# Attention with two MLPs on one core: the scores of 512 keys wait for the maximum of the fourth block back instead of the third

**Trace summary.** How to read it: one execution, slowest core, us unless ns; L and a number is a source line. 1 busy time by engine, 2 the same in 40 slices (tenths; PEclk the granted TensorE clock), 3 DMA queues, 4 the chain that set the end, 5 groups by cost and what they waited for, 6 DMA issues and landing times.

```text
span 822.6 us, 14937 instructions
## 1 busy us (share of the span) xinstructions
PE 805.1 (98%) x4716; PEld 743.2 (90%) x4716; DVE 539.8 (66%) x1224; ACT 374.5 (46%) x853; POOL 289.1 (35%) x304
## 2 busy tenths in 40 slices
PE   5999999999999999999999999999999999999998
PEld 4888888888899999999999999999998888888886
DVE  6799999988699843443443343344446888888872
ACT  6799999998611211211211111111116566666643
POOL 5888889999665210010020002000446211111100
PEclk9999999999999999999999999999999999999999
DMA  7667667765355300010010030000131333333341
GB/s 175 157 157 171 173 169 174 175 154 140 98 167 146 85 0 1 1 39 1 1 39 1 1 64 1 1 1 1 51 128 52 114 111 143 133 129 128 128 141 51
DMA packets 63852, 74.06 MB, mean 90 GB/s; under 512 B 25856, under 2 KB 46976, under 8 KB 63808
## 3 DMA queue, kind: packets, MB, share of 16 engines
q1 hardware_dynamic: 63808, 73.48, 32.3%
HBM read 59.61 MB, written 13.84 MB: 89 GB/s over the span
## 4 chain that ended last, share of the span: by engine, by line
PE 86%; POOL 9%; issue 1%; DMA 1%; DVE 1%; ACT 1%; SPq 0%; POOLq 0%; DVEq 0%
PE bank L1146 24%; PE bank L1211 16%; PE bank L1252 11%; PE bank L1274 8%; PE bank L1215 8%; PE bank L1128 5%; PE bank L1104 4%; PE bank L1277 4%; PE bank L1091 3%; PE bank L1087 3%; POOL k_ll L540 2%; POOL q_hl L543 2%; POOL v_hl L555 1%; PE bank L1090 1%; POOL k_hh L538 1%
## 5 line engine op out<-in xcount | busy, mean ns | idle before, releaser
L731 ACT ACTIVATE slope_h<-bank 128x384 f32<-128x384 f32 x96 | 47.3, 492 | 316.9 <-PE bank L1146 275.5
L967 DVE TENSOR_TENSOR g<-bank,slope_h 128x384 f32<-128x384 f32 x96 | 53.4, 556 | 188.5 <-ACT slope_h L731 188.4
L1211 PE MATMUL bank<-gh,wouth 128*128 128x384 f32 x384 | 128.4, 334 | 0.6 <-DVE xT L979 0.6
L1146 PE MATMUL bank<-xh,winh 128*128 128x384 f32 x384 | 128.5, 335 | 0.4 <-POOL winl L608 0.4
L1211 PE MATMUL bank<-gh,woutl 128*128 128x384 f32 x384 | 128.3, 334 | 0.0
L1146 PE MATMUL bank<-xh,winl 128*128 128x384 f32 x384 | 128.3, 334 | 0.0
L1146 PE MATMUL bank<-xl,winh 128*128 128x384 f32 x384 | 128.3, 334 | 0.0
L673 ACT ACTIVATE sc<-sc,negmax 128x128 f32<-128x128 f32 (+4 forms) x160 | 95.9, 599 | 9.2 <-DVE negmax L876 7.4
L564 POOL TENSOR_TENSOR xT<-xT,xl 128x384 f32<-128x384 f32 x20 | 21.6, 1108 | 208.3 <-DMA xl<-rinv_scratch 208.3
L876 DVE CUSTOM_DVE_ANT_0 sc<-bank,dec 128x128 f32<-128x128 f32 (+4 forms) x160 | 86.1, 538 | 9.7 <-PE bank L1091 5.5
L882 DVE TENSOR_TENSOR ptl<-bank,pth 128x128 fp32r<-128x128 f32 (+4 forms) x160 | 77.7, 485 | 11.7 <-ACT pth L682 7.1
(11 more groups left out here) (111 smaller groups left out, 1724.5 us busy)
## 6 DMA issues: line engine op xcount, KB each, us to landing
qk_raw<-in_qkT SPq DMA_DIRECT2D x64, 288.0 KB, 4.3
dec<-cum_scratch SPq DMA_DIRECT2D x31, 288.0 KB, 3.6
y_scratch<-yq SPq DMA_DIRECT2D x17, 512.0 KB, 2.6
yT<-y_scratch SPq DMA_DIRECT2D x68, 128.0 KB, 2.6
win_raw<-in_w_in SPq DMA_DIRECT2D x24, 256.0 KB, 3.0
wout_raw<-in_w_out SPq DMA_DIRECT2D x18, 256.0 KB, 2.7
out_x<-o_t SPq DMA_DIRECT2D x18, 256.0 KB, 2.9
v_raw<-in_v SPq DMA_DIRECT2D x32, 128.0 KB, 3.1
```

Of the source, the lines that this page charges most:

```text
L1146: last = mm(o, w[:, n, k, :], x[:, k, :], start=(m == 0), stop=(m == len(passes) - 1))
L1211: mm(bank[:, 4 + k, 0:CH], w[:, n, P * k:P * k + P], gh[n % 2][:], start=(n == 0 and w is wouth), stop=False)
```

**Old kernel.**

- Time, median of 3 runs: 825.69 us (824.82 to 830.26)
- Profiled execution: 824.41 us, its span 822.6 us
- TensorE (PE) busy: 805.1 us, 98%
- VectorE (DVE) busy: 539.8 us, 66%
- ScalarE (ACT) busy: 374.5 us, 46%
- GpSimd (POOL) busy: 289.1 us, 35%
- Granted TensorE clock: 0.998

**Reference program.**

```python
def _attn_ref(q, k, v, f) -> np.ndarray:
    B, H, S, D = q.shape
    scale = 1.0 / np.sqrt(D)
    scores = scale * np.matmul(q, k.transpose(0, 1, 3, 2))
    log_f = np.log(np.clip(f, 0.0001, 1.0))
    cum = np.cumsum(log_f, axis=-1)
    decay = cum[:, :, :, None] - cum[:, :, None, :]
    causal = np.triu(np.ones((S, S), dtype=bool), k=1)
    scores = np.where(causal, -1000000000.0, scores + decay)
    scores = scores - np.max(scores, axis=-1, keepdims=True)
    attn = np.exp(scores)
    attn = attn / (np.sum(attn, axis=-1, keepdims=True) + 1e-09)
    return np.matmul(attn, v).astype(np.float32)
```

**Modification.** The scores of block i = 3 (512 keys) wait for the maximum of the fourth block back; all other blocks still wait for that of the third block back. For i = 3 the fourth block back is the last that used its bank. In the first pair this makes the wait of k = 3 one for a count of 0.

```diff
@@ def scores(hp, k) @@
                 if early_pair and k == 2:
                     pe.wait_ge(first_lo, 4)
                 if not (early_pair and k < 3):
-                    pe.wait_ge(sc_read, s - 2)
+                    pe.wait_ge(sc_read, s - 3 if i == 3 else s - 2)
                 lhs = q_hl[hh][:, P * i:P * i + P]
                 b, at = score_bank(k), score_column(k)
                 w = width(i)
```

**Estimate beforehand.** The prediction took TensorE to bound the attention stage, busy 39.94 of the 40 us from 100 to 140. With 0 us removed out of 32 waits and 0 us added, it forecast 825.5 us, range 823.0 to 828.5.

**Effect.** New time over old: 0.9971, so close to no change.

The changed kernel took 823.52 us (median of 22 executions, 821.94 to 826.21), the kernel before 824.95 us (median of 22). The ratio of the two is 0.9971, with a 95% interval of 0.9959 to 0.9984, that is 1.3 to 3.4 us less: a small gain, but clear of the noise. The time lies inside the predicted range, near its lower end; that there is a gain at all was not forecast.

The account below looks back on a forecast made before the run.

Parts of the forecast that it names:

- the changed waits never come last: TensorE's waits ahead of scores of 512 keys: maximum over 1.86 us earlier in steady work, 0.98 us in the prologue.
- the loop's register instructions could cost up to 5.6 us: Longer sequencer work ahead of 28 looped blocks, about 0.2 us each, ending at 831.3 us; slower by over 1%: chance 0.01.
- The sum is 0 us removed: Attention stage, TensorE's 32 waits ahead of scores of 512 keys: 0 us removed, 0 us added, no instruction or transfer moved.

Follow-up runs that it names:

- before, again: The kernel before, with no edit, timed against itself: 825.21 us against 825.88 us, ratio 0.9999 (0.9984 to 1.0014).

**Why the prediction was right about the waits and wrong about the time.**

**The cause of the gain.** The kernel before lost time because `dec`, the decay of a head that VectorE adds to the scores, was loaded too late for head 4, the first head of the third pair, and the change brought it earlier in a roundabout way: the count of 0 in one wait of the first pair brought a fetch of TensorE's instructions forward, out of the way of the DMA issues that SyncE makes ahead of that load. The number that shows the cost: with the load of dec moved ahead of that of v (the values), and nothing else, the kernel took 822.80 us against 824.76 us, as much as the change gains or more, and with the change on top of it 823.13 us, no further gain that these runs could show.

**That the changed waits never come last: right.** The forecast said that the maximum of the third block back is done 1.86 us before the scores of 512 keys can start in steady work, and 0.98 us in the first head, so that waiting for an older maximum moves nothing. After the change the two distances are 1.87 and 0.98 us: these scores start no sooner behind that maximum than before. With the 28 waits of the loop changed alone the ratio was 1.0002 (0.9988 to 1.0016).

**That the loop's register instructions could cost up to 5.6 us: a rival that did not come.** The change even took one such instruction out of each of the 14 passes of the loop on TensorE (14923 instructions instead of 14937), where the forecast said that none is added or moved. With the waits of the loop changed alone, and so these 14 gone, nothing changed in the time, and two heads in steady work take 12.6 us in both kernels.

**"The sum is 0 us removed": wrong, and this is the step that failed.** The step took a wait that is always met to be without effect on anything, and counted no transfer as moved; the transfer that moved is a fetch of instructions, which starts at 25.27 us instead of 30.35 us in the two profiles. The measured ratio is 0.9971 (0.9959 to 0.9984), about 2.4 us less, or 1.4 us by the medians. That 823.52 us still lies inside the range of 823.0 to 828.5 us is owed to the range, which was set by the spread between executions and not by this cause. With the wait of k = 3 (the 512 keys of the first head) changed alone, from a count of 1 to a count of 0, the kernel took 823.66 us against 824.76 us (ratio 0.9980, 0.9968 to 0.9992); with that of k = 8 (the same block of the second head) alone, from 6 to 5, it took 825.94 us (ratio 1.0006, 0.9991 to 1.0021). Neither wait comes last in any trace, and the number of the instructions is the same. What does differ is when a fetch of 16,384 bytes of instructions on queue 8 starts, and with it when the load of dec for head 4 is issued and when VectorE starts the first block of head 4 (all in us; the last two columns are median times):

```
                                   fetch    dec      block    kernel    kernel
                                   starts   issued   starts             before
before                             30.35    33.05    37.33    824.95
before, again                      30.29    32.98    37.25    825.21    825.88
loop waits only                    29.56    32.68    36.97    825.54    825.88
TensorE kept busy in its stall     27.09    33.16    37.36    825.47    825.88
wait of k = 8 only                 31.30    34.77    39.11    825.94    824.76
dec ahead of v                     29.56    31.18    34.97    822.80    824.76
changed (count 0 at k = 3)         25.27    31.89    35.60    823.52    824.95
first pair's waits only (count 0)  25.36    31.84    35.98    823.24    825.88
wait of k = 3 only (count 0)       24.76    31.43    35.88    823.66    824.76
changed, dec ahead of v (count 0)  26.13    30.99    36.47    823.13    824.76
```

In one profiled execution of each kernel, the fetch comes at 24.8 to 26.1 us in all four with the count of 0 and at 27.1 to 31.3 us in all six without it. In three of the first four it falls into a time in which SyncE issues nothing; in the fourth, from 26.13 to 27.34 us, an issue of qk_raw starts during it and takes 0.52 us as ever. In the other six an issue that starts during the fetch is stretched: the last of four stores to rinv_scratch (L392) to 1.04 to 1.51 us instead of 0.31 us, or the issue of v behind them to 1.20 or 1.26 us instead of 0.43 us, or, where the fetch came at 27.09 us, one of qk_raw to 1.27 us instead of 0.54 us. Each of these six ends 0.34 to 0.38 us behind the end of the fetch. It costs the queue 0.7 to 1.2 us, and dec stands at its end.

The same is seen where SyncE issues other transfers. In the kernel before, a fetch on queue 8 runs from 733.84 to 735.11 us, and of these two issues of the same store the second starts during it:

```profile
724.14 0.43 SPq L489 DMA_DIRECT2D out_x<-o_t  x1
734.19 1.52 SPq L489 DMA_DIRECT2D out_x<-o_t  x1
```

Over the ten traces, 30 of the 69 DMA issues of SyncE that start during such a fetch take 0.8 to 1.6 us, and of the 3884 that meet none 16 take over 0.7 us. So a fetch does not stretch every issue that it meets, but most long issues lie on one.

**How about 1 us of the queue becomes 1 to 3 us of the kernel.** In nine of the ten traces the first block of head 4 starts 0.33 or 0.34 us behind the last update that tells of dec's landing, and 3.7 to 4.5 us behind the issue of dec: at 37.0 to 39.1 us in the five kernels with the late fetch, at 35.6 to 36.0 us in the three with the early one, and at 34.97 us with dec ahead of v. The tenth is the changed kernel with dec ahead of v, where dec landed at 34.61 us, the block started at 36.47 us, and 3.4 us at the lower clock lay ahead of it. A late dec can also hold up later heads, since the load of dec for a head waits until an earlier head's scores are read. VectorE's waits ahead of L876 from 34 to 95 us, in the kernel with the loop's waits changed alone (clock 1.000, fetch at 29.56 us):

```profile
DVE sc L876 <- DMA dec<-cum_scratch: 3.3, 2, 2.2
...
DVE sc L876 <- PE bank L1104: 0.8, 1, 0.8
DVE sc L876 <- PE bank L1091: 0.5, 1, 0.5
```

These are 4.6 us. In the changed kernel (clock 1.000, fetch at 25.27 us) the same list has only

```profile
DVE sc L876 <- PE bank L1104: 0.8, 1, 0.8
```

and in the kernel with dec ahead of v 0.2 us. The spans of the three are 823.8, 820.7 and 820.0 us. This pair shows it at its plainest. The sum of the waits alone does not order all kernels, as it also depends on how soon TensorE and VectorE come to head 4: it is 1.1 us in the kernel before, which came there late, and 1.8 us in the one with the wait of k = 3 changed alone, whose span was 820.4 us. From head 4 to head 14 the five kernels with the late fetch and dec behind v took 63.0 to 64.8 us, all others 62.9 to 63.1 us.

**The clock was the strongest rival, and it fell as the main cause.** The profiled execution of the kernel before has 3.4 us at the lower of TensorE's two clock levels (1.2 instead of 2.4 GHz) from 21.3 us on, behind a stall of 1.6 us for q_hl (the split q, from GpSimd), and the changed kernel's has not, though it stalled for 1.9 us; head 2 came 1.36 us later in the kernel before. Looking only at the two profiles, one would put the gain down to this. But with TensorE kept busy through the stall by 16 added small matmuls (which moved its fetches too, the first to 27.09 us) nine of 12 executions ran at a clock of 1.000 and took 825.28 us in the median, no less than the kernel before beside it at that clock (825.2 us in six executions). And with only the waits of the first pair changed the kernel took 823.18 us at a clock of 1.000 (five executions), so the gain is there with the clock the same. What a full clock at head 2 gives back is spent on waiting for dec at head 4: with the loop's waits changed alone head 2 came 1.42 us sooner than in the kernel before and head 4 only 0.36 us, behind a wait of 2.2 us.

**What stays open.** Why a count of 0 instead of 1 in a wait brings the fetch forward is not shown by any trace; the fetch starts behind 190 to 201 of TensorE's recorded matmuls and weight loads in the four kernels with the count of 0 and behind 263 to 275 in the other six. That the fetch stretches SyncE's issues is read from their overlap, not from an experiment that moved the fetch by itself; one profile for each kernel is also few, and their stretches at the lower clock differ (3.4 us in the kernel before, 6.8 us in that with the wait of k = 8 changed alone), which also moves SyncE's work. That a late dec costs time is shown by moving its load; that it carries the whole gain of the change is not, as with dec early a gain of 1 us would lie within the spread.

**What to carry to other kernels.**

Look at the order in which an engine issues its DMAs: a transfer that its consumer needs soonest should not stand behind one with slack, since a delay of the issuing engine is passed on to the last in the row. A change of a few tenths of a per cent with no visible wait behind it can come from such a side effect; split the edit into its parts and time each before explaining it. And where one profile shows a tempting difference, such as a stretch at the lower clock, test it by itself: it may be time that would be waited away a little later.

**What the runs showed of the hardware that was not expected.**

- Queue 8 seems to carry TensorE's instructions: from 210 us on, in the kernel before, its 26 fetches of 16,384 bytes lie on average 253 of TensorE's recorded matmuls and weight loads apart. The Trainium skill, page "Runtime: NRT & Kernel Launch", section "Instruction fetch mechanics", tells that an engine's sequencer refills its instruction memory in blocks of 16 KiB, 256 instructions, through a DMA queue of its own; the trace agrees. It calls the cost of this "mostly hidden". For TensorE it was, which is busy for 594.54 of the 596 us from 224 to 820 us, across 25 such fetches; for the engine that issued DMAs at that time it was not, and there the measurement decides.
- Such a fetch can slow another engine's DMA issues: one issue of v took 1.26 us instead of 0.43 us, four issues of rinv_scratch 2.70 to 3.11 us instead of 1.92 to 1.96 us, and a store of the output at 734 us 1.52 us instead of 0.43 us.
- The immediate value in a wait that is met anyway can move the time of a fetch, from 30.3 to 24.8 us here, and so the kernel's time by 0.2 to 0.3%.
